# Banded and pooled attention ahead of two mixture-of-experts layers: q and k arrive as columns, pooling by head pair, the gate's logits one slot later

**Trace summary.** How to read it: one execution, slowest core, us unless ns; L and a number is a source line. 1 busy time by engine, 2 the same in 40 slices (tenths; PEclk the granted TensorE clock), 3 DMA queues, 4 the chain that set the end, 5 groups by cost and what they waited for, 6 DMA issues and landing times.

```text
span 819.7 us, 15862 instructions
## 1 busy us (share of the span) xinstructions
PE 759.1 (93%) x5011; PEld 625.6 (76%) x5012; DVE 496.1 (61%) x944; ACT 353.5 (43%) x466; POOL 196.5 (24%) x241
## 2 busy tenths in 40 slices
PE   4588988898999999999999988899999999999994
PEld 3477877787788877888777867778888888888883
DVE  6667666644985897888988866831435433455210
ACT  3345455444154463545552624013536534556321
POOL 1565465430111121112111100102211211221211
PEclk9978699876999999999999998989999999999997
DMA  9988632255691464445655430431444641662110
GB/s 171 192 171 191 136 83 82 70 174 214 222 361 48 151 233 154 141 141 170 227 179 205 136 133 27 142 117 40 151 141 153 220 146 61 209 207 80 38 38 17
DMA packets 101288, 118.18 MB, mean 144 GB/s; under 512 B 63231, under 2 KB 67839, under 8 KB 101120
## 3 DMA queue, kind: packets, MB, share of 16 engines
q1 hardware_dynamic: 90256, 88.22, 36.8%
q0 software_dynamic: 7200, 22.55, 8.0%
q10 hardware_dynamic: 3792, 6.87, 2.3%
HBM read 100.58 MB, written 18.09 MB: 145 GB/s over the span
## 4 chain that ended last, share of the span: by engine, by line
PE 63%; DVE 14%; issue 9%; ACT 3%; SPq 3%; DVEq 2%; POOL 2%; DMA 2%; ACTq 0%; POOLq 0%
PE psum L1232 15%; PE psum L1204 14%; PE psum L1210 8%; PE psum L1237 7%; PE psum L1219 3%; DVE w_lo L797 3%; DVE psum L955 2%; PE psum L1190 2%; PE psum L1124 2%; SPq L319 2%; PE psum L1085 2%; PE psum L1108 2%; PE psum L1041 2%; DVE l_now L955 1%; PE psum L1252 1%
## 5 line engine op out<-in xcount | busy, mean ns | idle before, releaser
L797 DVE TENSOR_TENSOR w_lo<-staged,w_hi 128x1024 f32 (+1 forms) x128 | 148.1, 1219 | 25.6 <-issue 21.8
L1232 PE MATMUL psum<-w_hi,hid_hi 128*128 128x512 f32 x352 | 141.7, 402 | 4.5 <-ACT hid_hi L656 2.9
L1204 PE MATMUL psum<-w_hi,x_hi 128*128 128x512 f32 x352 | 142.8, 406 | 1.6 <-ACT x_hi L635 1.6
L1204 PE MATMUL psum<-w_lo,x_hi 128*128 128x512 f32 x352 | 140.1, 398 | 0.0
L944 DVE TENSOR_TENSOR hid_lo<-psum,hid_hi 128x1024 fp32r<-128x1024 f32 x44 | 53.7, 1220 | 140.7 <-ACT hid_hi L656 140.7
L1232 PE MATMUL psum<-w_lo,hid_hi 128*128 128x512 f32 x352 | 137.9, 392 | 0.0
L606 ACT ACTIVATE w_hi<-staged 128x1024 f32 (+1 forms) x128 | 124.7, 1048 | 2.5 <-issue 2.5
L629 ACT ACTIVATE y_sb<-psum,gate_list 128x512 f32<-128x512 f32 x44 | 30.3, 689 | 203.0 <-PE psum L1237 200.0
L955 DVE CUSTOM_DVE_ANT_0 psum<-y_sb,wg 128x512 f32<-128x512 f32 x168 | 109.8, 724 | 0.0
L1210 PE MATMUL psum<-w_hi,x_lo 128*128 128x512 f32 x352 | 90.0, 397 | 3.4 <-DVE x_lo L938 3.4
L649 ACT ACTIVATE hid<-psum 128x1024 f32<-128x1024 f32 x44 | 45.1, 1026 | 101.2 <-PE psum L1210 101.2
(11 more groups left out here) (179 smaller groups left out, 997.0 us busy)
## 6 DMA issues: line engine op xcount, KB each, us to landing
staged<-in_moe_w SPq DMA_DIRECT2D x128, 512.0 KB, 5.5
y_rows<-y_sb POOLq DMA_DIRECT2D x22, 256.0 KB, 4.5
v<-in_v SPq DMA_DIRECT2D x8, 576.0 KB
x_rows<-x_out ACTq DMA_DIRECT2D x18, 256.0 KB, 3.5
q_raw<-in_q SPq DMA_DIRECT2D x16, 256.0 KB, 5.1
k_raw<-in_k SPq DMA_DIRECT2D x16, 256.0 KB, 5.2
v_win<-in_v SPq DMA_DIRECT2D x28, 140.0 KB
wg<-in_w_gate_t ACTq DMA_DIRECT2D x1, 2048.0 KB, 9.5
```

The source lines that it names most:

```text
L797: w.tensor_tensor(w_lo[:, at], staged[:, c * PIECE:(c + 1) * PIECE], w_hi[:, at].bitcast(F32), ALU.subtract).then_inc(lo_done[half], 1)
L1204: m.matmul(psum[:, c, :], x_hi[:, i, :], wt[:, o:o + 512], start=(i == 0 and wt is w_hi), stop=False)
L1232: m.matmul(psum[:, 5, :], hid_hi[:, i, :], wt[:, o:o + DM], start=(i == 0 and wt is w_hi), stop=False)
```

**Old kernel.**

- time before, median of 3: 819.39 us (818.09 to 820.52)
- profiled execution, its own time: 821.36 us
- its span: 819.7 us
- busy over the span: TensorE, VectorE, ScalarE, GpSimd: 93%, 61%, 43%, 24%
- bytes moved in the first four fortieths of the span: 171, 192, 171, 191 GB/s
- bytes moved in the twelfth fortieth, the highest: 361 GB/s
- VectorE busy in 0 to 10 us: 7.30 us, of which the memset of v_win 3.47 us
- granted clock, 80 to 100 us: 0.56
- granted clock, 120 to 150 us: 1.00
- granted clock, 160 to 180 us: 0.60
- TensorE busy, 80 to 100 and 160 to 180 us: 19.78 and 19.92 us of 20
- TensorE busy, 130 to 150 us: 16.42 us of 20

**Reference program.**

```python
# q, k, v: [4, 8, 576, 64] f32; Sd = 144
q_d = q.reshape(B, H, Sd, 4, D).mean(axis=3)          # the same for k_d, v_d
out_up = np.repeat(softmax(scale * q_d @ k_d.T) @ v_d, 4, axis=2)
mask = np.abs(pos[:, None] - pos[None, :]) < 4
out_local = softmax(where(mask, scale * q @ k.T, -1e9)) @ v
x = (out_up + out_local).transpose(0, 2, 1, 3).reshape(2304, 512)
# layer 1, 8 experts, top 1; w1 [8, 512, 1024], w2 [8, 1024, 512]
x = gate_w * sigmoid(x @ w_output_gate)[e] * (relu(x @ w1[e]) @ w2[e])
# layer 2, top 1, gated by its softmax weight alone
out = gate_w * (relu(x @ w1[e]) @ w2[e])
```

**Patch.** q and k are given to the kernel as columns (head dimension on partitions, tokens along them), k with three zero columns at both ends of each batch, and v as rows of all heads, padded in the same way. The transposes, the copies to qT and kT and the rings of raw tiles go. The loads of batch 0 are split by head pair, and v4, the rows of v to be pooled, is loaded between the second and third pair. VectorE pools q and k for one head pair at a time, two pairs ahead of slot 0 and each other one at the end of the slot two before its unit. The building of the routing tables and the mask moves from the start of VectorE's program to slot 2; the memset of v_win goes. The logits of a local unit are formed one slot later, on a third buffer of turned rows. v4 lies in the second half of the weight staging area, so the first weights wait for the last pooled v. The order of the first units changes a little, too.

```diff
-        names = ("p00:5 p01:6 p02:7 p03:8 l0:9 l1:10 l2 p10:11 l3:12 p11 p12 p13:13 l4:14 l5:15 p20:16 l6:17 p21 l7 "
-                 "p22 l8 p23 l9 p30 l10 p31 l11 p32 l12 p33 l13 l14 l15 l16 l17").split()
+        names = ("p00 p01 p02 p03 l0 p10 l1 p11 l2 p12 l3 p13 l4 p20 l5 p21 l6 p22 l7 p23 l8 "
+                 "l9 p30 l10 p31 l11 p32 l12 p33 l13 l14 l15 l16 l17").split()
-        v4 = sb_early("v4", [HALF, 2 * H, FACTOR * D])
+        v4 = staged[0:HALF, W1_SIZE:].rearrange("p (c f d) -> p c f d", c=2, f=FACTOR)
-        xT = [sb_early(f"xT{i}", [P, HP, P]) for i in range(2)]
+        xT = [sb_early(f"xT{i}", [P, HP, P]) for i in range(3)]
...
+            def load_qk(b, pairs, done):
+                for cols, dram, rows in ((kT, k_cols, SP_ROWS), (qT, q_cols, S)):
+                    sp.dma_start(cols[:, pairs, b * rows:(b + 1) * rows],
+                                 dram[:, pairs, b * rows:(b + 1) * rows]).then_inc(done, 16)
...
+            load_qk(0, slice(0, 1), qk_first[0])
+            load_qk(0, slice(1, 2), qk_first[1])
             load_v4(0)
+            load_qk(0, slice(2, 3), qk_first[2])
+            load_qk(0, slice(3, 4), qk_first[3])
+            load_windows(0)
+            load_windows(1)
+            load_qk(1, slice(0, HP), qk_in[1])
...
+                        if b + 2 < B:
+                            load_qk(b + 2, slice(0, HP), qk_in[b + 2])
...
                 if layer == 0:
+                    sp.wait_ge(v_pooled, B)
                     load_expert(0)
...
+            def pool_pair(b, pair):
+
+                at = b % 2 * SD
+                dve.wait_ge(qk_first[pair] if b == 0 else qk_in[b], 32)
+                w.tensor_reduce(k_pool[:, pair, at:at + SD],
+                                kT[:, pair, b * SP_ROWS + BAND:b * SP_ROWS + BAND + S].rearrange("p (j f) -> p j f", f=FACTOR),
                                 X_AXIS, ALU.add).then_inc(pooled, 1)
+                w.tensor_reduce(q_pool[:, pair, at:at + SD],
+                                qT[:, pair, b * S:(b + 1) * S].rearrange("p (j f) -> p j f", f=FACTOR),
                                 X_AXIS, ALU.add).then_inc(pooled, 1)
...
-            for t in order.first:
-                pool_tile(t)
+            dve.wait_ge(consts, 6)
+            pool_pair(0, 0)
+            pool_pair(0, 1)
             for k in order.slots:
+                if k == 2:
+                    tables()
                 if order.unit(k):
                     maxima(k)
                 if order.unit(k - 3, "local"):
                     add_pooled(k - 3)
                 if order.unit(k):
                     sums(k)
-                for t in order.turned(k):
-                    pool_tile(t)
+                if order.unit(k + 2, "pooled"):
+                    pool_pair(*order.units[k + 2][1:])
...
-            for t in order.first:
-                turn_tile(t)
             for k in order.slots:
                 if order.unit(k):
                     scores(k)
+                if order.unit(k - 5, "local"):
+                    gate_logits(order.units[k - 5][1])
                 if order.unit(k - 2):
                     turn_probs(k - 2)
                 if order.unit(k - 4, "local"):
                     rows(order.units[k - 4][1], k - 4)
                 if order.unit(k - 3):
                     times_v(k - 3)
-                for t in order.turned(k):
-                    turn_tile(t)
-                if order.unit(k - 4, "local"):
-                    gate_logits(order.units[k - 4][1])
```

More of the change, by code:

```diff
@@ L37 @@
 POOL_RING = 2 * SD
-RAW, WINDOWS, QT, OUTS = 3, 4, 11, 3
+SP_ROWS = S + 2 * BAND
+WINDOWS, OUTS = 4, 3
 NTILE = (N - E) // P + E
@@ L67, in __init__ @@
     def __init__(self):
-        names = ("p00:5 p01:6 p02:7 p03:8 l0:9 l1:10 l2 p10:11 l3:12 p11 p12 p13:13 l4:14 l5:15 p20:16 l6:17 p21 l7 "
-                 "p22 l8 p23 l9 p30 l10 p31 l11 p32 l12 p33 l13 l14 l15 l16 l17").split()
[L70 to L75, removed]
+        names = ("p00 p01 p02 p03 l0 p10 l1 p11 l2 p12 l3 p13 l4 p20 l5 p21 l6 p22 l7 p23 l8 "
+                 "l9 p30 l10 p31 l11 p32 l12 p33 l13 l14 l15 l16 l17").split()
+        self.units = [("pooled", int(u[1]), int(u[2])) if u[0] == "p" else ("local", int(u[1:])) for u in names]
         self.n = len(self.units)
-        self.slots = range(self.n + 4)
+        self.slots = range(self.n + 5)
         self.v_steps = {}
-        for b, slots in enumerate(((0, 1, 2), (5, 6, 7), (11, 12, 13), (18, 19, 20))):
+        for b, slots in enumerate(((0, 1, 2), (4, 5, 6), (11, 12, 13), (19, 20, 21))):
             for f, slot in enumerate(slots, 1):
                 self.v_steps[slot] = (b, f)
[L83 to L90, removed]
         self.n_pooled = {k: sum(u[0] == "pooled" for u in self.units[:k]) for k in range(self.n + 1)}
@@ L95, in unit, with attention_moe @@
         return found if kind is None or (found and found[0] == kind) else None
-    def turned(self, k):
-        return self.tiles[k] if k < self.n else []
     def place(self, unit):
         return self.units.index(unit)
[L104 to L117, removed]
+def attention_moe(nc, q_cols, k_cols, v_rows, w_gates1, moe_w1, moe_w2, w_gate2, w_gate2_t, moe2_w1, moe2_w2, out):
     ctx = ExitStack()
@@ L173, in sb_early @@
             return early.enter_context(nc.sbuf_tensor(name, shape, dt))
+        qT = sb_early("qT", [P, HP, N])
+        x_out = [sb_early(f"x_out{i}", [P, DM]) for i in range(OUTS)]
         mask = sb_early("mask", [P, 4, KS])
@@ L192, in attention_moe @@
         d_out = sb_early("d_out", [P, HP, N // FACTOR])
-        xT = [sb_early(f"xT{i}", [P, HP, P]) for i in range(2)]
-        x_out = [sb_early(f"x_out{i}", [P, DM]) for i in range(OUTS)]
+        xT = [sb_early(f"xT{i}", [P, HP, P]) for i in range(3)]
         row_max = sb_early("row_max", [P, 3, H])
@@ L237, in attention_moe @@
         tr, ps_o, ps_x = 4, 6, 7
-        (consts, tok_table, wg_in, v4_in, turned_q, turned_k, q_ev, k_ev, pooled, v_part, v_pooled, scored, s_read, shifted_in,
+        (consts, tok_table, wg_in, v4_in, pooled, v_part, v_pooled, scored, s_read, shifted_in,
          s_exp, s_inv, s_norm, bank_full, bank_read, pv, out_read, x_ev, x_tr, x_copy,
-         l_mm, l_copy, cleared, zeroed, ident_done, band_done) = [sem(n) for n in (
-             "consts tok_table wg_in v4_in turned_q turned_k q_ev k_ev pooled v_part v_pooled scored s_read shifted_in "
+         l_mm, l_copy, cleared, ident_done, band_done) = [sem(n) for n in (
+             "consts tok_table wg_in v4_in pooled v_part v_pooled scored s_read shifted_in "
              "s_exp s_inv s_norm bank_full bank_read pv out_read x_ev x_tr x_copy "
-             "l_mm l_copy cleared zeroed ident_done band_done").split()]
+             "l_mm l_copy cleared ident_done band_done").split()]
         (shifted, exp_done, z_ready, z_done, hot_ready, ranked, meta_ready, pairs_ready, row_ready, pairs_listed,
@@ L260, in attention_moe @@
         lo_done = [sem("w1_lo_done"), sem("w2_lo_done")]
-        qk_in = [sem(f"qk_in{r}") for r in range(RAW)]
+        qk_first = [sem(f"qk_first{pair}") for pair in range(HP)]
+        qk_in = [None] + [sem(f"qk_in{b}") for b in range(1, B)]
         v_in = [sem(f"v_in{r}") for r in range(WINDOWS)]
@@ L279, in pooled_scores @@
             return score_banks(k)[0:HALF, :, 0:2 * SD].rearrange("p s (c n) -> p s c n", c=2)
[L281 to L286, removed]
         def window_loads(i):
[L290 to L295, removed]
+            return 16 * SUBS * (i // WINDOWS + 1)
         def first_use(j):
@@ L335, in load_windows @@
                     b, g = divmod(i * SUBS + half, SUBS_A_BATCH)
[L336 to L341, removed]
-            for t in order.first:
-                load_raw(t)
-            load_v4(0)
[L346 to L350, removed]
+                    at = b * SP_ROWS + g * QS
+                    sp.dma_start(v_win[:, i % WINDOWS, half, :], v_rows[at:at + KS, :]).then_inc(v_in[i % WINDOWS], 16)
+            load_qk(0, slice(0, 1), qk_first[0])
+            load_qk(0, slice(1, 2), qk_first[1])
+            load_v4(0)
+            load_qk(0, slice(2, 3), qk_first[2])
[3 more added lines that the diff above has]
+            load_qk(1, slice(0, HP), qk_in[1])
+            load_windows(2)
+            load_windows(3)
             for slot in order.slots:
-                for t in order.turned(slot):
-                    if t + RAW < TOK_TILES:
-                        load_raw(t + RAW)
                 if slot in order.v_steps:
@@ L532, in _ @@
             act.dma_start(wg2_cols[:, :, :], w_gate2.rearrange("(k p) e -> p k e", p=P)).then_inc(wg_in, 16)
[L534 to L543, removed]
             def probs_out(k):
@@ L582, in exps @@
                                  scale=SCALE / FACTOR ** 2).then_inc(s_exp, 1)
-            for t in order.first:
-                tile_out(t)
             for k in order.slots:
+                if order.unit(k - 5, "local"):
```

(91 more changed lines are left out.)

31 lines of the change are left out of this document (6 added, 25 removed).

**Estimate beforehand.** Only the attention stage was to move, bounded by the first tiles' arrival and turning, then by TensorE alternating with VectorE's latency chain. Start 9 plus transposes 8 minus pooling 5 made 12 us less: 807 us, range 797 to 816.

**After the run.** The kernel now needs 1.2% less time.

The changed kernel takes 810.04 us in the median of 16 runs (805.04 to 814.62); the kernel before took 820.00 us in the 16 runs beside them (813.58 to 829.20). The ratio is 0.9879, with a 95% interval of 0.9856 to 0.9902: 10 us, or 1.2%, faster. The forecast was 807 us, in a range of 797 to 816.

The account below looks back on a forecast made before the run.

Parts of the forecast that it names:

- The start: Up to the first local unit: taken up at about 35 us, 9 us earlier, with two pairs, v4 and two pairs loaded.
- the value of the transposes in the slots: Slots behind the first local unit: removing transposes and their copies gains only about 8 us, as VectorE's latency chain stands below.
- the forecast's own prices: Attention stage: 18 local units at 4.5 us, 12 pooled at 3.25, nine tile poolings at 1.3, tail of 10: 142 us.
- The pooling: VectorE's chain behind the first local unit: eleven pair poolings, 16.5 us in place of 12, so 5 us more.
- The two together: Slots behind the first local unit: 8 us less for the transposes and copies, 5 us more for pooling.
- The strongest case against the forecast: Attention stage: tables and poolings bare, TensorE's time idle, GpSimd's sums delaying; ends at 198 us, kernel 823; slower 0.05.

**Why the prediction came out close, with one term wrong.**

**The main cause is the earlier start.** Columns as they are read need no turning, and one head pair of the first batch is enough for the first pooled unit, where before all five tiles that cover the batch had to be loaded, turned and copied. VectorE took up the first pooled unit at 8.2 us and not at 22.3, and the first local unit at 33.4 us and not at 44.1. That lead of 10.7 us is the gain: 10 us by the times (820.0 to 810.0 us, ratio 0.9879, 0.9856 to 0.9902). It was shown by taking it away: with VectorE held back ahead of the first local unit, so that this came 13.7 us later, and all else of the change left in, the kernel took 825.05 us, 16 us more by the ratios to the kernel before (about 3 us either way). It was then 0.7% slower than that one, with a first local unit 3.0 us later.

**The start was forecast well.** The forecast had the first local unit at 35 us, a lead of 9 us, by counting bytes over the rate of the first slices and adding the tables. The columns of the third pair had landed at 15.2 us and those of the fourth by 19.7, where 16 to 20 was said for all four. The routing tables, which VectorE builds ahead of the first local unit, took 4.7 us where 4 was said. Of the 10.7 us, 3.7 belong to the short packets: the kernel before with q and k in rows of 2 KB, and nothing else changed, took up its first local unit at 40.4 us. It still took 818.81 us (ratio 1.0000, 0.9966 to 1.0033), so the packets alone gain nothing that can be measured. The other 7 us came only with the rest of the change, the turning of the first tiles above all; no run took that out alone.

In the first 45 us the kernel before moved 8.31 MB at 185 GB/s, 28,565 of its 29,860 packets under 512 B, and the changed one 10.71 MB at 238 GB/s with 1,408 of 5,331 under 512 B. With nothing changed but the longer rows it was 9.89 MB at 220 GB/s, with 6,084 of 11,471. The Trainium skill, in "DMA: Bandwidth & Descriptors", section Specifications, gives 512 B as the least transfer for line rate. By that rule the short packets should cost rate, and the traces agree in direction.

**The step that failed is the value of the transposes in the slots.** The forecast took 8 us off for the tiles turned behind the first local unit, TensorE's work and ScalarE's copies, as the difference between the 150 us that the stage took there and 142 us of pure VectorE chain. TensorE's part of it measured nothing. With the transposes of nine tiles (72, of 273 ns) put back into the changed kernel, it took 807.24 us, a ratio of 0.9862 (0.9802 to 0.9921) beside 0.9879 without them: 1 us less, with some 5 us either way, which leaves out 8.

The difference of 8 us was there, but most of it was in another place. By the forecast's own prices the chain up to the last local unit is 127 us, and the kernel before took 129.5 us for that (44.11 to 173.62 us). Behind it the forecast counted 14.5 us, and this tail took 20.2. So 5.7 of the 8 us lay in the tail, where no tile is turned: the last transposes start at 102.9 us. The changed kernel's tail took 21.7 us, at a granted clock of 0.63 as against 0.75. And where TensorE binds ahead of the tail, the remaining matmuls fill it by themselves: at 112 to 124 us the changed kernel has it busy for 12.00 us of 12 at a clock of 0.50, and its mean clock behind the first local unit is 0.81 as against 0.82. The forecast's prices also don't meet the row that they were read beside: 4.5 us for a local and 3.25 for a pooled unit make 7.75 where the two took 7.52, and with that figure the chain is 139 us and the term would have been 11, further off.

**The pooling was forecast with the right sign.** The forecast put 5 us more on VectorE's chain, eleven poolings by pair of 1.5 us in place of nine by tile of 1.3. Each pair's pooling measures 1.38 us of reductions and makes the step of a pooled and a local unit 8.83 us and not 7.53, 1.3 us more. A tile's pooling made the step from one local unit to the next 5.54 us in the kernel before, where 4.40 is the step without one, 1.1 us more. Eleven times 1.3 less nine times 1.1 is 4 us, an estimate from these steps. With the twelve poolings of the last three batches left out, the kernel took 799.21 us (ratio 0.9739), 11 us less than with the change. That is the price of all twelve, of which the kernel before paid most as well.

**The two together** were to bring 3 us in the slots. By the times they brought nothing: the gain of 10.0 us (about 2 us either way) is 0.7 us less than the lead of 10.7. The traces can't place so little. The stage behind the first local unit took 149.7 us before and 151.9 us in the changed kernel, but 145.4 us in the kernel with the start held back and 144.0 us in the one with the transposes put back, which have the same chain through VectorE. So the sum came near, 807 us for 810.0, partly by luck: the start brought 1.7 us more than forecast and the slots 3.7 us less. If the pooling cost 4 us more and the slots as a whole lost only 0.7, something else in the change gave about 3 us back. ScalarE's copies and VectorE's waits for them went too and were in no run put back, so whether it was these stays open.

The strongest case against the forecast was that tables and poolings lie bare on the chain while TensorE's removed time was idle time anyway. The first half of that is what was measured: twelve poolings cost 11 us, and the tables 4.5 us of the start. The second half holds as far as the transposes go. It did not make the kernel slower because the start had gained more than they cost.

The later place of the gate's logits, on which the forecast put no price, carries nothing that the runs can see either: with the logits put back, and the third buffer of turned rows left in, the kernel took 811.99 us (ratio 0.9903, 0.9871 to 0.9935) and the last of them came at the same 185.2 us.

A lead is not worth its length everywhere, though. The kernel before with longer rows had 3.7 us of it and was no faster, and left open is how much of a still earlier start could be had. With the tables built ahead of the first pooling, the first local unit came another 4.5 us earlier, and the kernel took 813.17 us (ratio 0.9923, 0.9891 to 0.9956). Its trace shows 3.1 us lost to the rows of v of the second batch, which landed at 35.6 us. Some of that came back in the slots, and 2.3 us more went in the tail, which took 24.0 us at a clock of 0.57. Neither another order of those loads nor a second buffer for the rows of v was tried.

**What to carry to other kernels.**

When a stage takes longer than the sum of its chain, the difference is not yet the price of the work that is to be taken out. See first in which part of the stage it lies, here mostly in a tail without that work, and put the work back alone before it is booked as a gain. In a pipeline of dependent steps, look first at when the first unit can start and what it really needs, here one head pair and not five tiles. When a start is pulled forward, look at the loads behind it, since the next one that lands late takes the lead back.

**What the hardware showed that was not expected.**

The conversion that opens the tables, 128x128 from int32 to f32, took 0.23 us in the kernel before, and 2.23 us in slot 2 of the changed kernel. VectorE and GpSimd there:

```profile
21.19 2.23 DVE L641 CAST iota_row<-iota_i 128x128 f32<-128x128 int32 x1
```

```profile
20.98 2.35 POOL L405 TENSOR_TENSOR v_sum<-v_sum,staged 72x1024 f32<-72x1024 f32 x1
```

It ended 0.1 us behind GpSimd's sum of v, at 23.42 and 23.33 us, and it had started 0.2 us behind the sum's start. With the tables first, where GpSimd had no sum under way, it took 0.23 us again:

```profile
4.70 0.23 DVE L641 CAST iota_row<-iota_i 128x128 f32<-128x128 int32 x1 [3.34 <-POOL from_row_i L375]
```

So it did not run slowly beside GpSimd, it waited for it to end. The Trainium skill, in "SBUF — State Buffer", section Who interferes with whom, says that casts can enter a mode that uses the pair of ports shared with GpSimd, and that whoever comes second is blocked for the whole instruction. The trace agrees, with 2.0 us of blocking. The pooling reductions on VectorE show none of it: 0.74 us with or without a sum on GpSimd beside them.

The other one is how far the tail of the attention stage differs from trace to trace, along with the granted clock. The shortest and the longest tail in the traces, with the transposes put back and with the tables built first, for the same slots:

```profile
161.04:177.99 16.95, 14.75 (x201) 13.02 (x200) 5.06 (x9) 6.16 (x13) 3.37 (x3) 0.90 0.94 348
160.25:184.28 24.03, 20.89 (x168) 18.43 (x168) 5.06 (x9) 5.95 (x12) 3.37 (x3) 0.57 0.70 258
```

The other tails lie between them: 19.0 us at a clock of 0.72 with the start held back, 20.2 at 0.75 in the kernel before, 21.7 at 0.63 in the changed one. These 7 us are most of what the change gained, and what follows the last logits took 625.6 to 627.9 us in all eight traces. A single trace of each kernel would not have told the effects here from each other.
